# Slot items of an FFN grouped: five places on TensorE become two

**Profile.** The page is one execution under the profiler, slowest core; times in us unless marked ns, Lnnn a source line. Parts: engine busy times, 40 slices in busy tenths (PEclk is TensorE's granted clock), DMA queues, the critical chain, the costliest instruction groups (busy, mean ns, idle before and its releaser), DMA issues.

```text
span 921.0 us, 17599 instructions
## 1 busy us (share of the span) xinstructions
PE 888.9 (97%) x7040; PEld 721.3 (78%) x7040; DVE 577.5 (63%) x1004; ACT 414.2 (45%) x824; POOL 387.4 (42%) x269
## 2 busy tenths in 40 slices
PE   4899999999999999998999999999999999999996
PEld 3667667677666676665999999999999999999733
DVE  7888898898898989865664434433433443433323
ACT  4666666666676666574542322322322322322202
POOL 3979999999999999997000000000000000000000
PEclk9999999999999999999999999999999999999998
DMA  7122112222212221203320000200000000477898
GB/s 238 34 76 78 37 70 79 78 79 79 78 53 78 78 68 41 93 3 113 115 70 1 1 1 1 92 2 1 1 1 1 1 1 1 137 229 228 290 383 310
DMA packets 47569, 76.38 MB, mean 83 GB/s; under 512 B 3328, under 2 KB 33152, under 8 KB 47488
## 3 DMA queue, kind: packets, MB, share of 16 engines
q1 hardware_dynamic: 47488, 75.26, 24.5%
HBM read 70.53 MB, written 4.72 MB: 82 GB/s over the span
## 4 chain that ended last, share of the span: by engine, by line
PE 60%; issue 21%; POOL 12%; DVE 2%; DMA 2%; SPq 1%; ACT 1%; POOLq 0%; DVEq 0%; ACTq 0%
POOL acc L1511 8%; PE psum L664 8%; PE psum L665 7%; PE psum L646 7%; PE psum L648 7%; PE psum L666 7%; PE psum L647 7%; PE psum L600 4%; POOL acc_early L1511 4%; PE psum L550 2%; PE psum L579 2%; PE psum L786 1%; SPq L481 1%; DVE mx L1137 1%; PE psum L582 1%
## 5 line engine op out<-in xcount | busy, mean ns | idle before, releaser
L922 ACT ACTIVATE pt<-psum 128x576 f32<-128x576 f32 x288 | 174.5, 650 | 119.7 <-PE psum L587 118.4
L1137 DVE TENSOR_REDUCE mx<-psum 128x1 f32<-128x512 f32 x256 | 161.6, 674 | 27.8 <-PE psum L550 27.6
L1344 DVE TENSOR_SCALAR gf<-gf 128x384 f32<-128x384 f32 x96 | 34.6, 360 | 196.3 <-ACT gf L1060 196.3
L600 PE MATMUL psum<-pt,vs 128*64 128x288 f32 x1152 | 153.6, 411 | 0.0
L1511 POOL TENSOR_TENSOR acc<-acc,pt 128x576 f32<-128x576 f32 x94 | 147.6, 1570 | 0.5 <-ACT pt L922 0.5
L1060 ACT ACTIVATE gf<-psum 128x384 f32<-128x384 f32 x96 | 47.2, 492 | 200.7 <-PE psum L648 200.1
L664 PE MATMUL psum<-gh,W 128*128 128x384 f32 x384 | 133.4, 347 | 0.0
L665 PE MATMUL psum<-gl,W 128*128 128x384 f32 x384 | 128.5, 335 | 0.0
L666 PE MATMUL psum<-gh,W 128*128 128x384 f32 x384 | 128.4, 334 | 0.0
L648 PE MATMUL psum<-xh,W 128*128 128x384 f32 x384 | 128.4, 334 | 0.0
L646 PE MATMUL psum<-xh,W 128*128 128x384 f32 x384 | 128.4, 334 | 0.0
(11 more groups left out here) (165 smaller groups left out, 2016.0 us busy)
## 6 DMA issues: line engine op xcount, KB each, us to landing
ring<-in_w SPq DMA_DIRECT2D x16, 1024.0 KB, 5.1
ring<-in_w SPq DMA_DIRECT2D x32, 512.0 KB, 7.9
vs<-in_v SPq DMA_DIRECT2D x16, 576.0 KB, 3.9
kraw<-in_kT SPq DMA_DIRECT2D x15, 576.0 KB, 3.7
qraw<-in_qT SPq DMA_DIRECT2D x15, 576.0 KB, 4.8
out<-ob SPq DMA_DIRECT2D x18, 256.0 KB, 3.8
wst<-in_w_in SPq DMA_DIRECT2D x16, 256.0 KB, 2.7
wst<-in_w_out SPq DMA_DIRECT2D x16, 256.0 KB, 3.2
```

Of the source, the lines that this page charges most:

```text
L600: ins = mm(psum[64 * s:64 * s + 64, O_BANK, 0:HALF], vs[:, p % NB, s, kt * D:(kt + 1) * D], pt[:, i % NPT, s, :], start=(kt == 0), stop=(k ...
L922: act.activation(pt[:, i % NPT, :, :], t_pair(("T", h, kt))[:, :, 0:HALF], ACT.Exp, scale=SCALE)\
L1137: dve.tensor_reduce(mx[:, b, u // 2, s, u % 2:u % 2 + 1], bank, AX.X, ALU.max).then_inc(s_red, 1)
```

**Timings so far.**

| | before |
|---|---|
| median of three runs | 923.46 us |
| the profiled execution, its time | 922.82 us |
| its span | 921.0 us |
| TensorE matmul busy | 888.9 us, 97% |
| TensorE weight load busy | 721.3 us, 78% |
| VectorE busy | 577.5 us, 63% |
| ScalarE busy | 414.2 us, 45% |

**Computes.**

```python
# attention: q, k, v are (4, 8, 1152, 64); queries are averaged in pairs
q_pool = q.reshape(B, H, S // 2, 2, D).mean(axis=3)
attn = softmax(q_pool @ k.T / sqrt(D)) ; x = attn @ v        # 2304 tokens x 512
# FFN: w_in 512 x 2048, w_out 2048 x 512
h = x @ w_in
g = np.where(h > 0.0, h, np.exp(np.minimum(h, 0.0)) - 1.0)
x = g @ w_out
# soft MoE: phi 512 x 32, w1 8 x 512 x 1024, w2 8 x 1024 x 512
logits = x @ phi
d = exp(logits - logits.max(0)); d /= d.sum(0) + 1e-09       # over tokens
slot_input = d.T @ x                                         # 32 slots x 512
slot_out[e] = np.maximum(slot_input[e] @ w1[e], 0.0) @ w2[e] # 8 experts, 4 slots each
c = exp(logits - logits.max(1)); c /= c.sum(1) + 1e-09       # over slots
out = c @ slot_out
```

**Change tried.** LTR moves from behind hidden tile 6 to behind tile 7, where DTR stands. YTR 0 and 2 move from behind tiles 8 and 10 to behind tile 9, with YTR 1. The order of the items in the PSUM rotation follows. ScalarE reads all three token tiles at f == 9 instead of one each at 9, 10 and 11. What is computed stays the same.

```diff
-    E_AT = {2: ("LP",), 3: ("LT",), 6: ("LTR",), 7: ("DTR",), 8: ("YTR", 0), 9: ("YTR", 1), 10: ("YTR", 2),
-            12: ("S",)}
+    E_AT = {2: (("LP",),), 3: (("LT",),), 7: (("LTR",), ("DTR",)), 9: (("YTR", 0), ("YTR", 1), ("YTR", 2)), 12: (("S",),)}
     h_items = [("SUM", NH - 1)]
     for c in range(NCH):
         for f in range(NF):
             h_items.append(("H", c, f))
-            if c and f in E_AT:
-                h_items.append((E_AT[f][0], c - 1) + E_AT[f][1:])
+            if c:
+                h_items += [(kind[0], c - 1) + kind[1:] for kind in E_AT.get(f, ())]
...
                     stage1(c, f)
-                    if c and f in E_AT:
-                        if E_AT[f][0] == "LTR":
+                    for kind in E_AT.get(f, ()) if c else ():
+                        if kind[0] == "LTR":
                             pe.wait_ge(s_lt, 3 * (c - 1) + 1)
-                        slot_item((E_AT[f][0], c - 1) + E_AT[f][1:])
+                        slot_item((kind[0], c - 1) + kind[1:])
...
-                    if f in (9, 10, 11):
-                        read_rows(c - 1, f - 9)
+                    if f == 9:
+                        for j in range(3):
+                            read_rows(c - 1, j)
```

**Estimate beforehand.** TensorE was taken as the limit where the change acts, so only the items' cost to TensorE counted. The sum was 923.46 - 1.45 (pair) + about 0.3 (token tiles) = 922.3 us, range 921.0 to 923.8.

**After the run.** New time over old: 0.998, so close to no change.

| | before | after |
|---|---|---|
| median of 19 runs | 923.45 us (922.5 to 924.79) | 921.6 us (920.72 to 923.05) |
| ratio | | 0.998, 95% interval 0.9974 to 0.9986 |

What follows compares the result with a forecast made beforehand.

Steps and rivals of the forecast that it cites:

- The pair's term: Logits and dispatch-weight transposes together: the second three pay no switch, 0.29 us saved a chunk, 1.45 us over five.
- The token tiles' term: Twelve transposes together cost 1.3 to 1.55 us, three places 1.33: nothing gained, or up to 1 us lost in all.
- The waits: PSUM bank and ScalarE's three reads: no new waits; one hidden tile about a microsecond late, needed some 8 us later.
- The way to the other side: Twelve transposes run at weight-load pace and TensorE pays a new drain between items with different banks: 925.5 us.
- two classes of the forecast: Outcome of the whole kernel: faster by over 0.2% (under 921.6 us) 0.25, within 0.2% 0.69, slower 0.06.

**Why the prediction was right.**

Forecast were 922.3 us, 921.0 to 923.8, with a time within 0.2% of before as the likeliest; measured were 921.6 us against 923.45, 1.85 us less, which is just at 0.2%. The direction and the mechanism held. The gain is 1.6 times the 1.15 us that the forecast's sum left.

**The main cause.** The transposes of the logits and of the dispatch weights use weights of 32 rows, among FFN matmuls with weights of 128 rows. TensorE's weight load stands idle for 0.25 us before such weights, and the whole switch there and back costs about 0.3 us. Put together, the two pay it once: they take 0.68 us extra a chunk instead of 2 x 0.50, over five chunks 1.6 us. (Extra is the time from the start of the last matmul of `stage1` ahead of them to the start of the second matmul of `stage2` behind them, less the 0.35 us that these two steps take with nothing between.) With this part of the change alone four chunks took 285.9 us, exactly as with the whole change (285.9; before 287.2), and the kernel ran in 0.998 (0.9972 to 0.9989) of the time before.

**That it is the switch, and not the number of places.** With the same items at the same two places, a token tile's 128-row transposes between the two 32-row groups gave 923.38 us and behind them 920.85 us; in the traces four chunks took 286.9 and 285.6 us. With true transposes over 96 rows, before whose weight loads no idle time stands, all five places of before were kept, each took 0.28 us extra instead of 0.50, and the kernel took 921.49 us, the gain of the change.

**The pair's term.** The saving was put at 0.29 us a chunk, 1.45 in all: 0.50 us less three steps of 0.07. It measured 0.32, 1.6 in all, since the second three add 0.18 us where 0.21 was counted. Mis-sized by a tenth, in the right place.

**The token tiles' term.** From the spacing of their weight loads, read from a group of four as 0.13 us, a loss of up to 1 us was allowed for, and 0.3 us of it went into the sum. It measured zero: twelve transposes in a row take 1.32 us extra, three times four took 3 x 0.44 = 1.32. With this part alone the kernel ran at 0.9995 (0.9987 to 1.0004) of before. In the row of twelve the loads themselves take 1.41 us, and so start (1.41 - 0.14) / 11 = 0.115 us apart and not 0.13. The steps from start to start of the matmuls were the right ones to count by. This allowance is most of what the forecast lacks to the 1.6 us of the traces.

**The waits.** It was forecast that no new wait comes up, and none did. The next matmul into the PSUM bank of hidden tile 9 starts 1.7 us after that bank has been read (543.51 and 545.23). ScalarE's three reads in a row last until 544.02, and the high part of that tile is made 0.39 us after it could have been, where a microsecond was forecast. The tile's own `stage2` comes only after two runs of `stage1` and one of `stage2` (12 x 0.173 = 2.08 us each) from 545.23 on, 6.4 us after its low part is ready at 545.03; 8 us were forecast.

**The way to the other side.** The strongest case against a gain was a drain of TensorE between items that write to different PSUM banks. The second group's weight loads start 0.19 us after the first group's, which is three loads about 0.06 us apart, so there is none.

What stays open is the 0.15 to 0.25 us between the 1.6 to 1.7 us in the traces and the 1.85 us in the runs; the interval of 1.3 to 2.4 us holds both. Behind the FFN the kernel's time varies by more than that, as the last section shows. The measured 921.6 us lies just on the edge between two classes of the forecast, and on which side of it a median falls is within the scatter of the runs (920.72 to 923.05).

**What to carry to other kernels.**

Sort small TensorE items by the shape of their weights, not by where they come from: one switch there and back between 128-row and 32-row weights cost 0.3 us here, one between 128-column and 32-column weights the same as far as one run shows, and putting items of full shape together gained nothing. Better still, give the small item the full shape if that adds no instructions: transposes of 96 rows took 0.28 us extra where those of 32 took 0.50, and one full 128x128 set in place of both small ones 0.33 where the pair took 0.68. Both thoughts together, with the sums moved beside the logits, brought 918.22 us, 0.9942 of before.

**What the hardware showed beyond that.**

**Rows cost nothing in a single weight load.** One fp32 load took 0.136 us at 32x128 and 0.140 us at 128x128. In a group they differ: three of 32x128 take 0.26 us and so start (0.26 - 0.136) / 2 = 0.06 us apart, three of 96x128 take 0.40 us and start 0.13 us apart. The Trainium skill, page "TensorE: Matmul & The Clock Gate", section "LDWEIGHTS (loading the stationary operand)", says that a 32x128 load takes the time of a 128x128 one, since the columns matter. For rows the traces agree with it, as long as one load is looked at; the switch around the 32-row loads is what they show beside it. Columns do matter, but less than in proportion: a load of 128x32 took 0.108 us, one of 128x128 0.140.

**A matmul in place of a transpose doubles the instructions.** Over the same 96x128 data, fp32 matmuls with the identity were six loads and six matmuls with 0.66 us extra, transposes three and three with 0.28.

**The clock falls in some executions where the FFN ends.** The windows of one microsecond in the profiled execution of the kernel after, behind the FFN:

```profile
core 0: us, PE busy (x) PEld busy (x) DVE busy (x) ACT busy (x) POOL busy (x), PEclk, DMA share, GB/s
866.00:867.00 1.00, 0.34 (x3) 0.28 (x4) 0.39 (x3) 1.00 (x5) 0.00 (x0) 1.00 1.08 378
...
869.00:870.00 1.00, 1.00 (x11) 0.82 (x14) 0.45 (x3) 0.00 (x0) 0.00 (x0) 0.56 1.10 389
870.00:871.00 1.00, 1.00 (x8) 0.15 (x4) 0.61 (x3) 0.28 (x1) 0.00 (x0) 0.50 1.08 382
871.00:872.00 1.00, 1.00 (x8) 0.15 (x4) 0.71 (x4) 0.00 (x0) 0.00 (x0) 0.50 1.10 388
872.00:873.00 1.00, 1.00 (x12) 0.25 (x8) 0.00 (x0) 0.00 (x0) 0.00 (x0) 0.73 1.08 383
```

TensorE was busy for 0.34 of one microsecond, waiting for ScalarE and VectorE, then for 0.99 and 0.76 of the next two, and the granted clock went to 0.50, the lower of its two levels (1.2 GHz), for about three microseconds. In the profiled execution of the kernel before TensorE has the same 0.34 us at that point and the clock stays at 1.00. So the execution of the kernel after was 2.05 us ahead when it read out the logits of the last chunk (865.19 before, 863.14 after; 0.4 of it stood before the first of the five chunks), and 0.5 us ahead when the experts' output was read (898.29 and 897.80). Most of the gain of the FFN is lost in this stretch, and another 0.7 us behind it, for which no cause was looked for; that is why the two spans look alike. Of the profiles of the eleven other kernels, the one with the token tile between the pair and the one with the sums beside the logits have the same fall, and the other nine do not. From the start of the FFN's last readout to the end the three with the fall took 59.1 to 60.1 us, the ten without 56.9 to 58.5. The same 0.34 us of work in a microsecond stand in at least two profiles without a fall (the kernel before and the one with the tile behind the pair), so that alone does not bring it about. What decides it was not tried.
